# Attention rows weighted after the value product, with the scores' scale inside the exponential

### What is the reference?

```python
q_bits = (np.einsum('bhsd,dk->bhsk', q, proj) > 0)      # k_bits alike
mask = q_bucket[:, :, :, None] == k_bucket[:, :, None, :]
scores = scale * np.matmul(q, k.transpose(0, 1, 3, 2))
scores = np.where(mask, scores, -1000000000.0)
scores = scores - np.max(scores, axis=-1, keepdims=True)
attn = np.exp(scores)
attn = attn / (np.sum(attn, axis=-1, keepdims=True) + 1e-09)
x = np.matmul(attn, v)                                   # then heads side by side: 1536 x 512
p = domain_probs / (domain_probs.sum(-1, keepdims=True) + 1e-09)
for e in range(4):
    x_out += p[:, e:e + 1] * (np.maximum(x @ w1[e], 0.0) @ w2[e])
h = x_out @ w_in
g = np.where(h >= 1, h, np.where(h <= -1, 0.0, (h + 1) ** 2 / 4))
out = g @ w_out
```

### Which lines change?

The scores' scale moves out of the K operand into the exponential's scale; a per-row scale of zero makes rows without a match uniform. Two one-column GpSimd instructions (`flag`) make the scale and the bias of each step between the maximum and the exponential. The instruction that normalises `probs`, and those that found unmatched rows and scaled raw K, are gone. The inverse sums go to DRAM as 128 rows of three numbers and come back broadcast over 64 partitions (`spread_weights`, `load_weights`); one GpSimd multiply of 128x384 (`weigh`) for every two pieces applies them to `x`. Q's columns are permuted on the host, so that the transposed order of the output is undone by a strided PSUM read. `probs` has five buffers in place of six, and the lags are new.

```diff
-    OPS, PROBS, G_TMP, GATED_TMP = 3, 6, 4, 3
+    OPS, PROBS, G_TMP, GATED_TMP = 3, 5, 4, 3
...
-        "exponentiate": [1.33, 0.95, 1.21, 1.06, 1.21, 1.21],
-        "normalise": [4.46, 3.46, 4.03, 3.78, 3.47, 2.88],
-        "find_unmatched": [3.11, 3.49],
...
+        "exponentiate": [1.58, 1.56, 1.06, 1.09, 1.37, 1.24],
+        "flag": [0.49, 0.99, 0.61, 0.27, 0.56, -0.15],
...
+        "spread_weights": [4.81, 5.21],
+        "load_weights": [6.14, 5.24],
...
-        "turn": [6.3, 6.17, 5.98, 6.3, 6.3, 5.98, 6.75, 6.17, 5.98],
+        "turn": [3.8, 3.67, 3.48, 3.8, 3.8, 3.48, 3.4, 3.75, 3.48],
...
-        "attend": [10.83, 11.42, 11.7, 10.79, 10.99, 12.13],
+        "attend": [7.83, 8.78, 9.06, 8.15, 8.38, 8.95],
...
+        "weigh": [10.33, 10.22],
...
+                    e.dma_start(weight_dram[j].rearrange("(p t) -> p t", t=HQ), row_weight[:, i:i + HQ]).then_inc(weights_stored[j % 2], 16)
...
+                    e.dma_start(query_weight[head_rows(j // 2), j % 2, :], weight_dram[j].partition_broadcast(D)).then_inc(
+                        weights_loaded[j % 2], 16)
...
-                    e.wait_ge(normed, (TURN * u + TURN - 1) // KT + 1)
+                    e.wait_ge(exp_done, (TURN * u + TURN - 1) // KT + 1)
...
-                    e.tensor_tensor(x_piece(j), psum[rows, OUT_BANK, 0:HALF], attn_lowpart[rows, :], ALU.add).then_inc(assembled, 1)
+                    e.tensor_tensor(in_order(x_piece(j)), turned_output(rows), in_order(attn_lowpart[rows, :]), ALU.add).then_inc(assembled, 1)
...
-                    e.wait_ge(assembled, 2 * BATCH_HEADS)
+                    e.wait_ge(weighed, BATCH_HEADS)
...
                 elif stage == "exponentiate":
                     i = key[0]
-                    e.wait_ge(negmax_done, i + 1)
+                    e.wait_ge(bias_found, i + 1)
...
-                                 bias=row_negmax[:, i:i + 1], accum_out=row_sum[:, i:i + 1]).then_inc(exp_done, 1)
+                                 bias=row_bias[:, i:i + 1], scale=row_scale[:, i:i + 1], accum_out=row_sum[:, i:i + 1]).then_inc(exp_done, 1)
...
-                    e.activation(attn_lowpart[rows, :], psum[low_rows, OUT_BANK, 0:HALF], ACT.Copy).then_inc(lowpart_copied, 1)
+                    e.activation(in_order(attn_lowpart[rows, :]), turned_output(low_rows), ACT.Copy).then_inc(lowpart_copied, 1)
...
-                elif stage == "scale_k" and key[0] > 1:
-                    e.wait_ge(kq_high_done, key[0] - 1)
-                    raw, _ = held(key[0])
-                    e.tensor_scalar(raw, raw, kq_scale[:], 1.0, ALU.mult, ALU.mult).then_inc(k_scaled, 1)
...
-                elif stage == "find_unmatched":
+                elif stage == "flag":
 
                     i = key[0]
-                    e.wait_ge(negmax_done, i + HQ)
-                    e.tensor_scalar(row_even[:, i:i + HQ], row_negmax[:, i:i + HQ], BIG / 2, 1.0 / S, ALU.is_ge,
-                                    ALU.mult).then_inc(unmatched_found, 1)
-                elif stage == "normalise":
-                    i = key[0]
-                    e.wait_ge(unmatched_found, i // HQ + 1)
-                    e.wait_ge(sums_inverted, i // HQ + 1)
-                    e.tensor_scalar(probs[:, i % PROBS, :], probs[:, i % PROBS, :], row_weight[:, i:i + 1], row_even[:, i:i + 1],
-                                    ALU.mult, ALU.add).then_inc(normed, 1)
+                    e.wait_ge(negmax_done, i + 1)
+                    e.tensor_scalar(row_scale[:, i:i + 1], row_negmax[:, i:i + 1], BIG / 2, SCALE, ALU.is_lt, ALU.mult).then_inc(scale_found, 1)
+                    e.wait_ge(scale_found, i + 1)
+                    e.tensor_tensor(row_bias[:, i:i + 1], row_negmax[:, i:i + 1], row_scale[:, i:i + 1], ALU.mult).then_inc(bias_found, 1)
+                elif stage == "weigh":
+
+                    j = key[0]
+                    batch, n = divmod(j // 2, BATCH_HEADS)
+                    piece = x[:, batch, n // 2, columns(j % 2)]
+                    e.wait_ge(assembled, j + 1)
+                    e.wait_ge(weights_loaded[j % 2], 16 * (j // 2 + 1))
+                    e.tensor_tensor(piece, piece, query_weight[:, j % 2, :], ALU.mult).then_inc(weighed, 1)
```

More of the change, by code:

```diff
@@ L14, with build @@
 BIG = 2.0 ** 40
-def build(nc, qT, kT, v, proj, domain_probs, w1, w2, w_in, w_out, identity, flip, gate_dram, out):
+def build(nc, qT, kT, v, proj, domain_probs, w1, w2, w_in, w_out, identity, flip, gate_dram, weight_dram, out):
     HEADS, D, S = qT.shape
@@ L66, in build @@
-        "attend": [10.83, 11.42, 11.7, 10.79, 10.99, 12.13],
[L67 to L70, removed]
+        "exponentiate": [1.58, 1.56, 1.06, 1.09, 1.37, 1.24],
+        "flag": [0.49, 0.99, 0.61, 0.27, 0.56, -0.15],
+        "add_epsilon": [3.75, 3.87],
+        "invert": [4.12, 3.49],
+        "spread_weights": [4.81, 5.21],
+        "load_weights": [6.14, 5.24],
+        "turn": [3.8, 3.67, 3.48, 3.8, 3.8, 3.48, 3.4, 3.75, 3.48],
@@ L71, in build @@
+        "high_turned": [4.17, 4.28, 3.89, 4.21, 4.28, 3.94, 3.87, 4.01, 3.61],
+        "low_turned": [4.88, 4.62, 4.03, 3.88, 4.3, 4.19, 4.01, 4.3, 4.12],
+        "attend": [7.83, 8.78, 9.06, 8.15, 8.38, 8.95],
+        "copy_lowpart": [10.02, 9.98],
+        "assemble": [10.37, 10.04],
+        "weigh": [10.33, 10.22],
+        "load_qk": -10.73,
         "high_qk": -10.12,
[L72 to L75, removed]
+        "low_qk": [-9.87, -7.74],
@@ L76, in build @@
+        "move_high": -8.01,
+        "move_low": -6.41,
+        "experts": [-1.77, 2.16, 2.39],
         "first_head": [-4.56, -4.46, -4.36, -4.26, -4.16],
[L77 to L82, removed]
@@ L94, in build @@
-        "high_x": [97.24, 97.7, 97.99, 98.19, 98.39, 98.79, 99.05],
-        "low_x": [97.24, 97.84, 98.04, 98.24, 98.44, 98.57, 99.04],
+        "second_load": -5.71,
+        "second_high": [-2.42, -2.22, -1.73],
+        "second_low": [-3.14, -2.59, -2.49],
+        "second_head": [1.93, 2.11, 1.81, 2.63, 3.03],
+        "third_head": [-7.16, -4.89, -5.02, -6.44, -4.49, -5.01, -0.11, -0.11, -0.11, -0.11, -0.36],
+        "fourth_head": [-12.65, -6.58, -4.11, -5.43, -6.28, -6.8, 0, 0, 0, -0.38, 0],
@@ new lines, in build @@
+        "project": [-4.51, -2.65],
+        "mask_bits": [-3.43, -1.88],
+        "mask_rows": -1.2,
+        "load_v": 1.64,
+        "high_v": 3.59,
+        "low_v": 5.52,
+        "load_first": [3.08, 6.59, 9.08, 11.7, 50.74, 51.29, 56.72, 57.91],
+        "sum_weights": [20.01, 24.66, 26.28, 32.14],
+        "split_weights": [26.54, 30.81, 31.49, 38.19, 41.16, 41.84, 47.0, 48.71, 50.86, 53.64, 54.86, 56.86, 58.86, 59.22],
+        "split_second": [71.92, 77.55, 83.22, 85.47],
+        "sum_x": [62.79, 68.94, 77.06, 80.67],
@@ L96, in build @@
+        "high_x": [95.06, 95.73, 96.02, 96.26, 96.42, 96.78, 97.08],
+        "low_x": [94.9, 95.5, 95.7, 95.9, 96.1, 96.23, 96.7],
         "product": [
-            98.28, 99.13, 99.28, 99.78, 100.77, 100.78, 102.1, 105.48, 105.68, 105.88, 106.08, 106.28, 106.48,
-            106.68,
+            96.25, 97.1, 97.25, 97.75, 98.74, 98.75, 100.07, 103.45, 103.65, 103.85, 104.05, 104.25, 104.45,
+            104.65,
         ],
-        "copy_first": [99.19, 105.68],
+        "copy_first": [97.53, 104.14],
@@ L101, in build @@
         "combine": [
-            99.18, 99.58, 100.28, 100.48, 100.88, 101.28, 103.2, 105.54, 105.64, 106.38, 106.43, 106.58, 106.76,
-            106.98,
-        ],
-        "high_hidden": [103.95, 104.05, 104.15, 104.25, 106.15, 106.55, 106.75, 107.02],
-        "low_hidden": [104.51, 104.61, 104.71, 104.98, 106.61, 107.04, 107.31, 107.51],
+            97.07, 97.47, 98.17, 98.37, 98.77, 99.17, 101.74, 103.43, 103.53, 104.27, 104.32, 104.47, 104.65,
+            104.87,
+        ],
+        "high_hidden": [102.22, 102.32, 102.46, 102.52, 104.42, 104.82, 105.02, 105.29],
@@ L107, in build @@
+        "low_hidden": [102.41, 102.51, 102.61, 102.88, 104.51, 104.94, 105.21, 105.41],
     }
@@ L115, in attention_order @@
         for i in range(STEPS):
-            for stage in ("score", "find_max", "exponentiate", "normalise"):
+            for stage in ("score", "find_max", "flag", "exponentiate"):
                 at(i + LAGS[stage][i % KT], stage, i)
         for i in range(0, STEPS, HQ):
-            for stage in ("find_unmatched", "add_epsilon", "invert"):
+            for stage in ("add_epsilon", "invert", "spread_weights", "load_weights"):
                 at(i + LAGS[stage][i // HQ % 2], stage, i)
@@ L130, in attention_order @@
                 at(t + LAGS[stage][j % 2], stage, j)
+            if j // 2 % 2:
+                at(t + LAGS["weigh"][j % 2], "weigh", j)
         for h in range(HEADS):
@@ L140, in attention_order @@
             else:
-                later = {2: LAGS["third_head"], 3: LAGS["fourth_head"]}.get(h, 12 * [0])
-                for n, stage in enumerate(("load_qk", "scale_k", "high_qk", "move_high", "move_low")):
```

(83 more changed lines are left out.)

16 lines of the change are left out of this document (removed).

### What did one profiled run look like?

The page is one execution under the profiler, slowest core; times in us unless marked ns, Lnnn a source line. Parts: engine busy times, 40 slices in busy tenths (PEclk is TensorE's granted clock), DMA queues, the critical chain, the costliest instruction groups (busy, mean ns, idle before and its releaser), DMA issues.

```text
span 1003.5 us, 16781 instructions
## 1 busy us (share of the span) xinstructions
PE 980.5 (98%) x5600; PEld 943.7 (94%) x5600; DVE 715.1 (71%) x1186; ACT 561.4 (56%) x1268; POOL 756.7 (75%) x833
## 2 busy tenths in 40 slices
PE   5999999998999999999999999999999999999998
PEld 4999999998999999999999999999997998889987
DVE  6999999998665556657766555665677667876664
ACT  5989999997343333434434333243446665766653
POOL 4688999986247866679875786667989779897782
DMA  6644564410422112220242211222012221122301
GB/s 159 160 114 127 136 168 126 128 48 1 148 85 84 41 44 85 84 85 11 74 147 85 85 43 43 84 86 84 34 52 84 84 85 42 43 85 85 132 15 64
DMA packets 41653, 84.57 MB, mean 84 GB/s; under 512 B 4320, under 2 KB 7008, under 8 KB 41568
## 3 DMA queue, kind: packets, MB, share of 16 engines
q1 hardware_dynamic: 41248, 83.10, 27.3%
q10 hardware_dynamic: 320, 0.39, 0.1%
HBM read 63.79 MB, written 3.17 MB: 67 GB/s over the span
## 4 chain that ended last, share of the span: by engine, by line
PE 80%; POOL 9%; DVE 5%; issue 2%; ACT 2%; SPq 1%; DMA 0%; POOLq 0%; ACTq 0%; DVEq 0%
PE psum L708 38%; PE psum L677 31%; PE psum L784 4%; PE psum L771 3%; POOL w_lo L1223 2%; POOL probs L1327 2%; DVE probsT_lo L1000 2%; DVE row_negmax L991 2%; PE psum L757 2%; PE psum L759 2%; POOL h_lo L1249 1%; PE psum L736 1%; POOL w_lo L1244 1%; POOL kq_raw L1305 1%; ACT probs L1159 0%
## 5 line engine op out<-in xcount | busy, mean ns | idle before, releaser
L677 PE MATMUL psum<-x_hi,w_hi 128*128 128x384 f32 x672 | 225.6, 336 | 3.2 <-issue 2.5
L677 PE MATMUL psum<-x_hi,w_lo 128*128 128x384 f32 x672 | 224.7, 334 | 0.0
L677 PE MATMUL psum<-x_lo,w_hi 128*128 128x384 f32 x672 | 224.7, 334 | 0.0
L1223 POOL TENSOR_TENSOR w_lo<-w_sums,w_hi 128x256 fp32r<-128x256 f32 x192 | 150.6, 791 | 57.7 <-ACT w_hi L1052 57.6
L1223 POOL TENSOR_TENSOR w_lo<-w_raw,w_hi 128x256 fp32r<-128x256 f32 x144 | 117.0, 813 | 91.7 <-ACT w_hi L1052 91.7
L708 PE MATMUL psum<-h_lo,w_hi 128*128 128x384 f32 x512 | 171.1, 334 | 0.0
L708 PE MATMUL psum<-h_hi,w_lo 128*128 128x384 f32 x512 | 171.1, 334 | 0.0
L708 PE MATMUL psum<-h_hi,w_hi 128*128 128x384 f32 x512 | 171.1, 334 | 0.0
L1074 ACT ACTIVATE a_b<-psum 128x384 f32<-128x384 f32 x48 | 23.4, 488 | 204.1 <-PE psum L677 204.1
L677 PEld LDWEIGHTS psum<-x_hi,w_hi 128*128 128x128 f32 x672 | 126.2, 188 | 6.4 <-issue 6.0
L917 DVE TENSOR_TENSOR gated_tmp<-psum,gate 128x384 f32<-128x384 f32 x112 | 62.1, 556 | 92.6 <-PE psum L708 74.8
(11 more groups left out here) (103 smaller groups left out, 2179.2 us busy)
## 6 DMA issues: line engine op xcount, KB each, us to landing
w_raw<-in_w SPq DMA_DIRECT2D x30, 1024.0 KB, 5.2
w_raw<-in_w_in SPq DMA_DIRECT2D x8, 1024.0 KB, 5.0
w_raw<-in_w_out SPq DMA_DIRECT2D x8, 1024.0 KB, 5.2
v_raw<-in_v SPq DMA_DIRECT2D x16, 192.0 KB, 2.4
gate<-gate_dram SPq DMA_DIRECT2D x2, 1536.0 KB, 6.5
out<-x SPq DMA_DIRECT2D x12, 256.0 KB, 4.2
kq_raw<-in_kT SPq DMA_DIRECT2D x13, 192.0 KB, 3.2
kq_raw<-in_qT SPq DMA_DIRECT2D x13, 192.0 KB, 3.4
```

Source lines behind the costliest of these rows:

```text
L677: done = e.matmul(psum[:, bank, 0:HALF], left, right, start=t == 0 and n == 0, stop=t == HK - 1 and n == 2)
L1223: e.tensor_tensor(w1_lo[:, m, k, :, :], a_raw(m, k), w1_hi[:, m, k, :, :].bitcast(F32), ALU.subtract).then_inc(w1_low_done, 1)
```

### How long did it take before?

| | us |
|---|---|
| median of 3 runs (lowest, highest) | 1007.31 (1006.6, 1007.36) |
| profiled execution's own time | 1005.26 |
| its span in the profile | 1003.5 |
| TensorE busy in the span | 980.5 (98%) |
| VectorE, ScalarE, GpSimd busy | 715.1, 561.4, 756.7 |
| GpSimd normalising `probs` (L1327), 96 instructions | 97.1 (1017 ns each) |
| ScalarE exponential (L1159), 25 to 255 us | 905 ns each, and 205 ns to read the sum |

### What was expected?

The prediction took TensorE to bound attention, with gains only at its ends: 1.5 us filling and 2.5 us ending, about 4 us less. With 0.5 us given back for flag stalls, it forecast 1003.8 us, range 999.5 to 1009.0.

### Faster or slower?

Run time went up by 1.1%.

The changed kernel took 1018.23 us (median of four executions, 1015.88 to 1020.43) against 1007.24 us. The ratio is 1.0108, with a 95% interval of 1.0092 to 1.0125: about 11 us slower. The profiled execution took 1020.23 us, with a span of 1018.4 us; it is one of the two longer ones of the four, and the profiled execution before (1005.26 us) was a short one, so the spans differ by more than the medians do.

What follows compares the result with a forecast made beforehand.

Steps and rivals of the forecast that it cites:

- TensorE sets the pace in the middle: Middle of attention, 120 to 160 us: TensorE busy 40.00 of 40 us, its work unchanged, so no gain there.
- less work for GpSimd gains nothing there: Middle of attention: roughly 98 us off GpSimd and 62 on, all on an engine that does not set the end.
- The sizes of the new GpSimd work: GpSimd in attention: two tiny instructions a step, about 0.24 us each, and 16 multiplies estimated at 1 us.
- The small transfers and the late multiply hide behind the attention of later heads: Attention: the small transfers and late multiply were expected to be hidden, with no cost entered in the sum.
- The risk that the exponential now waits for GpSimd: Attention steps: 0.1 us a step would end near 1013 us; 0.5 us given back; slower by over 0.2% had 0.19.
- It feeds TensorE earlier while attention fills: Start of attention: transposes directly follow the exponential, feeding TensorE earlier; a gain of 1.5 us.
- The 2.5 us at the end of attention: End of attention: without normalisation in GpSimd's queue, the 2.15 us gap and smaller ones before give 2.5 us.

### Why was the prediction wrong?

A time of 1003.8 us, 4 us less than before, was forecast; it became 1018.2, 11 us more. The main cause: the change hung new waits into the two paths that feed the exponential (the loads that SyncE issues, and the way from the row maximum through the flags), and made the exponential itself longer. The next scores wait for it, and TensorE, busy all the time in the middle of attention, had no room to hide that. With the small transfers taken out the ratio to the kernel before fell from 1.0108 to 1.0059, with the exponential's new scale and its wait for the flags undone to 1.0058, with both to 1.0017: each gives back about 5 us, and together 9 of the 11. The other 2 us are no third cost of the change. Where the exponential does not wait for the flags, ScalarE comes to the split of the first V before its load has landed and stands 2.80 to 2.97 us; the changed kernel has no such wait there. With that load issued earlier as well, the ratio was 0.9994 (0.9985 to 1.0003). So the transfers cost about 0.49%, and the exponential's side the other 0.65%. The earlier load was not tried in the changed kernel itself.

That TensorE sets the pace in the middle, and that less work for GpSimd gains nothing there, was right. GpSimd's busy time fell from 38.2 to 24.2 us between 120 and 160 us, and TensorE went from 40.00 to 38.75 us busy. The sizes of the new GpSimd work were right too: flags of 229 and 197 ns against the 0.24 us forecast, the late multiply 1.01 us against 1.

"The small transfers and the late multiply hide behind the attention of later heads" is the step that failed furthest. Their data is needed late, and so it looked free; but the instructions that issue them stand in SyncE's one order, ahead of the loads of the next heads. SyncE stood 82 us at them between 24 and 240 us. The load of the fifth head's K left at 43.67 us where it had left at 30.77, ScalarE waited 7.2 us in all for such loads, and the exponentials behind that wait came late. With the transfers gone it left at 32.41 us, and TensorE's wait for exponentials fell from 8.3 to 2.3 us. The Trainium skill, in the section "Anatomy of one DMA — SWDGE (gpsimd) path" of the page DMA: Bandwidth & Descriptors, says that a wait on a semaphore happens on the issuing sequencer and not in the DMA engines. These traces, with another issuing engine, agree: the load stood behind the wait of another transfer.

The risk that the exponential now waits for GpSimd was named, with an end near 1013 us as its price, but it entered the sum with only 0.5 us. With that wait alone taken away the ratio fell from 1.0108 to 1.0057, about 5 us, although this kernel stalls anew at the split of the first V. The other part of this side was not in the prediction at all: reading the scale from a tile made the exponential 993 ns in place of 905. With a constant scale it took 902 ns, and the ratio fell to 1.0063, about as much as without the wait. The Trainium skill's page ScalarE: Activation LUTs, in "What ACT_TABLE_LOAD costs", gives about 93 ns for each operand of one value per partition; the measured 91 agrees. Why 0.09 us off the exponential brings about as much as 0.43 us of flags off the way to it is settled only in part. The new stall took TensorE 2.31 us in the kernel without the wait and hardly shows in the one with the constant scale (0.16 us), where ScalarE's wait for Q and K fell as well, from 7.2 to 3.3 us. ScalarE had little room, 37.5 us busy of 40 from 120 to 160 us, but which of its waits each relief ends was not separated.

"It feeds TensorE earlier while attention fills", counted as 1.5 us, failed as well. The first transposes do start earlier, at 22.94 us against 24.84, but the scores come later. The first row maximum ended at 15.46 us, and its flag ran at 17.27, behind other work of GpSimd, the last of it 0.99 us long. The exponential began at 17.80, and TensorE idled 2.80 us before the next scores at 18.94; before, it idled 1.87 us before the same scores, at 16.09. TensorE was busy 8.33 us in the first 20 us against 9.70 before, and 18.36 against 18.92 in the next 20. Without the transfers and the exponential's side, and with V loaded earlier, it was 9.99 and 19.07.

The 2.5 us at the end of attention failed because the gap moved. The 2.15 us gap that ended with GpSimd's low part of x is gone, but before the first product TensorE now stands 2.86 us for the last exponential, and 1.38 us later on for VectorE's sum into x. Before, the last exponential began 1.70 us after the last mask scores (231.07 to 232.77 us); now 4.68 us (247.20 to 251.88), because the new lags put splits of x for the first product ahead of the last maximum on VectorE and ahead of the last exponential on ScalarE. Fewer transposes and value products are left to fill that time, too, as more of them have run earlier; how much each takes was not separated. With the transfers and the exponential's side out and V loaded earlier, the gap is still 2.70 us.

### What carries over to other kernels?

A transfer whose data is needed late is free only if its issue is too: before adding one, look at what stands behind it in the issuing engine's order, and whether its wait ends before those are due. Where one engine is always busy, taking work off the others gains nothing, and a wait added to the loop that feeds it costs time. So price a new instruction between two engines by the whole path that it lengthens and by what can stand ahead of it, not by its busy time: where an exponential waited for its flags at 22.20 us, their 0.41 us made the way from the end of the maximum 0.62 us, and the first flag was held up 1.8 us behind other work. A repair that removes one wait can uncover the next, and then measures less than the wait had cost: a load of V that left about as late as before became a stall once the exponentials came sooner.

### What did the runs show of the hardware?

A scale from a tile cost ScalarE 88 to 94 ns an instruction (993 or 996 against 902 to 905 ns for 768 columns), and the split of K and Q, which lost such a scale in the change, fell by 104, from 951 to 847 ns. A store of 1.5 KB as 128 rows of three numbers took 2.9 us from issue to landing (median), and its way back, spread over 64 partitions, 3.6 us. Reading PSUM in this permuted order cost nothing: 551 against 549 ns for VectorE's sum into x, 485 against 486 ns for ScalarE's copy. The length of a single gap does not tell whether TensorE's clock falls. After gaps of 1.82 us (changed kernel, until 66.46 us) and 2.08 us (the kernel with the transfers and the exponential's side out, until 24.39 us) the granted clock fell from 1.00 to 0.50, that is from 2.4 to 1.2 GHz, soon after. After a gap of 2.86 us in the changed kernel and of 2.15 us in the kernel before it stayed at 1.00. In the first 20 us both of these traces read 1.00 as well, but there a pair of products took 1.01 us, as long as in a run that reads 0.50, so that reading is not to be relied on.
